# Reordering the first chunk's loads and issuing the first block's weight pieces from ScalarE's queue

## The diff under test

- The first chunk's `loads_beside` pieces (5 to 10), and pieces 3 and 4 ahead of the chunk, are now issued by ScalarE on its own queue (`load_piece(act, n)`), pieces 11 to 16 by SP at the end of its loop. Early piece 2 is issued one quad later. The quads beside which the high and low parts are made change with it; pieces 4 and 10 get their low part from Pool.
- The decays of quads 2, 3 and 4 of chunk 1 go to `x_raw`, free at that time, with semaphores of their own, and are issued early; the gates that `x_raw` receives later (`bring_gates(1)`) wait for quad 4 to be weighed.
- Beside hidden tile 0 VectorE weighs quad 0 of the next chunk behind `hidden_mult`, and no longer at the start of tile 1. This holds for all chunks.
- In the final chunk VectorE makes the two copies into `left` that ScalarE made between its copies into `x1T`.
- At the start the first load of `w1o_raw` is two DMAs with two semaphores, and `product_step(0, 0)` stands ahead of the mask's product.

The diff, with the moved body of `load_piece` cut:

```diff
@@ -215,17 +215,19 @@
         pieces += mx_third[0] + mx_third[1] + wo_half[:1] + mx_third[2] + wo_half[1:]
         N_PIECES = len(pieces)
 
-        early_loads = [[], [], [], [0], [], [1], [2], []]
+        early_loads = [[], [], [], [0], [], [1], [], [2]]
         early_hi = [[], [], [], [], [], [0], [1], [2]]
         early_lo = [[], [], [], [], [], [], [0], [1]]
-        loads_beside = [[], [3, 4, 5], [6], [7], [8], [9], [10], [11]]
-        loads_behind = [12, 13, 14, 15, 16]
-        hi_beside1 = [[3], [4, 5], [6], [7], [8], [9], [10], [11]]
-        hi_beside2 = [[12], [13, 14], [15], [16], [], []]
-        lo_beside1 = [[], [3, 4], [5, 6], [7], [8], [9], [10], []]
+        loads_ahead = [3, 4]
+        loads_beside = [[5], [], [6], [7], [8], [9], [10], []]
+        loads_behind = [11, 12, 13, 14, 15, 16]
+        hi_beside1 = [[], [3], [4, 5], [], [6], [7], [8], [9, 10]]
+        hi_beside2 = [[11, 12], [13], [14, 15], [16], [], []]
+        lo_beside1 = [[], [3], [5], [], [6], [7], [8], [9]]
         lo_beside2 = [[11], [], [15], [], [], []]
-        pool_behind = [12, 13, 14, 16]
-        pool_pieces = pool_behind
+        pool_within = [4]
+        pool_behind = [10, 12, 13, 14, 16]
+        pool_pieces = pool_within + pool_behind
         dve_pieces = [n for n in range(N_PIECES) if n not in pool_pieces]
 
         def piece_done(eng, n):
@@ -330,13 +332,24 @@
 
             return isinstance(c, int) and c == CHUNKS - 1
 
+        def aside(c, k):
+
+            return isinstance(c, int) and c == 1 and 2 <= k <= 4
+
+        def decay_loaded(c, k):
+
+            past = not isinstance(c, int) or c > 1 or k > 4
+            return once_loaded(c, k) - (16 * (2 - k % 2) if past else 0)
+
         def once_loaded(c, k):
 
             return 16 * (c * (QUADS // 2) + k // 2 + 1)
 
         def decay(c, k):
 
-            return decay0[:, k - 2, :] if isinstance(c, int) and c == 0 and k >= 2 else decay_s[:, k % 2, :]
+            if isinstance(c, int) and c == 0 and k >= 2:
+                return decay0[:, k - 2, :]
+            return x_raw[:, k - 2, :] if aside(c, k) else decay_s[:, k % 2, :]
 
         def c_parts(c):
 
@@ -383,31 +396,31 @@
+        def load_piece(eng, n):
+            kind, t, c0, w = pieces[n]
+            dst, sm = staged(n), stage_in[n % NSTAGE]
+            if n >= NSTAGE:
+                piece_done(eng, n - NSTAGE)
...
         @block.sync
         def _(sp):
-            def load_piece(n):
...
             def load_w3(t):
@@ -419,7 +432,9 @@
 
             def load_decay(c, k):
 
-                landed = decay_in[k] if isinstance(c, int) and c == 0 else quad_in[k % 2]
+                landed = decay_in[k] if aside(c, k) or isinstance(c, int) and c == 0 else quad_in[k % 2]
+                if aside(c, k):
+                    sp.wait_ge(s["turned"], 3)
                 sp.dma_start(decay(c, k), phi_d[c, k].partition_broadcast(P)).then_inc(landed, 16)
 
             def load_rows(c, k, rows):
@@ -442,9 +457,9 @@
                 sp.dma_start(qk_s[:, slot].rearrange("r a n -> r (a n)"), qkT[c, k]).then_inc(rows_in[slot], 16)
 
             def load_quad(c, k):
-                n = quad(c, k)
-                wait(sp, s["weighted"], n - 1)
-                load_decay(c, k)
+                if not aside(c, k):
+                    wait(sp, s["weighted"], quad(c, k - 4 if isinstance(c, int) and c == 1 and k in (5, 6) else k - 2) + 1)
+                    load_decay(c, k)
                 if not final(c):
                     load_keys(c, k)
 
@@ -494,6 +509,8 @@
                     sp.dma_start(f32(xT[half * REM:(half + 1) * REM, 2, 0, :]), y_d[c, 2 * P:MODEL, :]).then_inc(x_in[2], 16)
 
             def bring_gates(c):
+                if isinstance(c, int) and c == 1:
+                    sp.wait_ge(s["weighted"], quad(1, 4) + 1)
                 for u in range(2):
                     sp.dma_start(x_raw[:, u, :], ogT[c, u * P:(u + 1) * P, :]).then_inc(s["og_in"], 16)
                 for half in range(2):
@@ -559,7 +576,7 @@
                     sp.dma_start(e_d[1:CHUNKS].rearrange("c q (h t) -> (q h) c t", t=L),
                                  g_f[:, L:SEQ].rearrange("b (c t) -> b c t", t=L)).then_inc(s["e_out"], 16)
                 for n in early_loads[k]:
-                    load_piece(n)
+                    load_piece(sp, n)
             sp.wait_ge(s["phi_rest"], 16)
             sp.wait_ge(s["e_out"], 16)
 
@@ -575,41 +592,44 @@
                     load_stack(c + 1, k)
                     load_quad(c + 1, k)
                     load_values(c + 1, k)
-                    if first:
-                        for n in loads_beside[k]:
-                            load_piece(n)
                 if first:
+                    for k in range(2):
+                        load_fading(c + 1, k)
+                    load_decay(c + 1, 2)
                     stack_state(c)
                     load_stack(c + 1, 2)
-                for k in range(2):
-                    load_fading(c + 1, k)
+                    load_decay(c + 1, 3)
+                else:
+                    for k in range(2):
+                        load_fading(c + 1, k)
                 if last_stored:
                     store_group(c - 1)
                 if not first:
                     load_stack(c + 1, 2)
                 for k in range(2, QUADS):
                     load_quad(c + 1, k)
+                    if first and k == 2:
+                        load_decay(c + 1, 4)
                     if k >= 3:
                         ship(c + 1, k - 3)
                         load_fading(c + 1, k - 1)
                     if k + 1 < QUADS:
                         load_stack(c + 1, k + 1)
-                    if k == QUADS - 1:
+                    if k == QUADS - 1 and not first:
                         bring_gates(c + 1)
                     load_values(c + 1, k)
-                    if first:
-                        for n in loads_beside[k]:
-                            load_piece(n)
-                if first:
-                    for n in loads_behind[:2]:
-                        load_piece(n)
                 ship(c + 1, QUADS - 3)
                 load_fading(c + 1, QUADS - 1)
+                if first:
+                    load_piece(sp, loads_behind[0])
+                    bring_gates(c + 1)
                 ship(c + 1, QUADS - 2)
+                if first:
+                    load_piece(sp, loads_behind[1])
                 ship(c + 1, QUADS - 1)
                 if first:
                     for n in loads_behind[2:]:
-                        load_piece(n)
+                        load_piece(sp, n)
             body(0, False)
             with sp.Fori(1, CHUNKS - 2) as c:
                 body(c, True)
@@ -669,8 +689,10 @@
                 n, slot = quad(c, k), k % 2
                 if isinstance(c, int) and c == 0:
                     pool.wait_ge(decay_in[k], 16)
+                elif aside(c, k):
+                    pool.wait_ge(decay_in[k], 32)
                 else:
-                    pool.wait_ge(quad_in[slot], once_loaded(c, k))
+                    pool.wait_ge(quad_in[slot], decay_loaded(c, k))
                 d4 = decay(c, k).rearrange("p (h t) -> p h t", t=L)
                 pool.tensor_tensor(d4, d4, causal[:].unsqueeze(1).broadcast_to([P, HQ, L]), ALU.add).then_inc(s["masked"], 1)
 
@@ -702,6 +724,9 @@
                 mask(1, k)
                 weigh_keys(1, k)
                 set_ones(1, k)
+                if k == 3:
+                    for n in pool_within:
+                        piece_lo(pool, n)
             for n in pool_behind:
                 piece_lo(pool, n)
             with pool.Fori(2, CHUNKS - 1) as c:
@@ -941,7 +966,7 @@
                     pe.wait_ge(w3_in[t], 16)
                     pe.wait_ge(wout_in[t], 16)
                 if t == 0 and j == 1:
-                    pe.wait_ge(s["w3_second"], 16)
+                    pe.wait_ge(s["w3_second"], 32)
                 for i in range(4):
                     last = mm(product_bank(i)[:, 0:MODEL], w3_raw[:, t, j, i * P:(i + 1) * P],
                               w1o_raw[:, k, :], k == 0, k == AB_TILES - 1)
@@ -975,9 +1000,9 @@
             pe.wait_ge(s["warm_ok"], 1)
             for _ in range(WARM):
                 mm(ybank[:], hid[:, 0, 0:P], hid[:, 0, :], True, True)
+            product_step(0, 0)
             pe.wait_ge(s["mask_r"], 2)
             mm(acc[1][:], ident_r[:], causal_r[:].unsqueeze(1).broadcast_to([P, HQ, L]), True, False)
-            product_step(0, 0)
             pe.wait_ge(s["ident_ok"], 2)
             pe.wait_ge(s["stack_ok"], 3)
             turn_gates(ybank, 0, 0).then_inc(s["gt_ok"], 1)
@@ -1146,7 +1171,8 @@
                 copy(gm[:, i % 2, 0, :], hid[:, i % 2, :]).then_inc(s["gm_hi"], 1)
 
             act.dma_start(g_i[:], ig).then_inc(s["gates_in"], 16)
-            act.dma_start(w1o_raw[:, 0:W3_TILES, :], wout_rows[:, 0:W3_TILES, :]).then_inc(wout_in[0], 16)
```

(44 more changed lines are left out.)

## The program it belongs to

```python
def _attn_ref(q, k, v, i_gate, f_gate, o_gate):          # q, k, v, o_gate: 4 x 8 x 768 x 40
    ...
    for t in range(S):
        m_new = np.maximum(f_gate[:, :, t] + m, i_gate[:, :, t])
        f_stab = np.exp(f_gate[:, :, t] + m - m_new)
        i_stab = np.exp(i_gate[:, :, t] - m_new)
        m = m_new
        C = f_stab[:, :, None, None] * C + i_stab[:, :, None, None] * np.einsum('bhd,bhe->bhde', vt, kt)
        n = f_stab[:, :, None] * n + i_stab[:, :, None] * kt
        h_tilde = np.einsum('bhde,bhe->bhd', C, qt)
        denom = np.maximum(np.abs(np.einsum('bhd,bhd->bh', n, qt)[:, :, None]), 1.0)
        y[:, :, t] = 1.0 / (1.0 + np.exp(-o_gate[:, :, t])) * h_tilde / denom

def reference(...):
    x = attn_out.transpose(0, 2, 1, 3).reshape(3072, 320)
    x = (((x @ w1) * (x @ w2)) @ w3) @ w_out               # 320 -> 1024 -> 1024 -> 320
    h = np.maximum(np.maximum(x @ v1, x @ v2), x @ v3)     # 320 -> 768
    return h @ v_out                                       # 768 -> 320
```

## The kernel as it stood

| | before |
|---|---|
| time, median of 3 runs | 677.11 us (676.27 to 679.93) |
| the profiled execution's own time | 680.58 us |
| its span in the trace | 678.9 us |
| mean granted TensorE clock | 0.992 of full speed |
| PE (TensorE matmul) busy | 662.4 us (98%) |
| DVE (VectorE) busy | 424.4 us (63%) |
| ACT (ScalarE) busy | 291.8 us (43%) |
| POOL busy | 122.0 us (18%) |
| DMA moved | 81.21 MB, mean 120 GB/s |

### Its profile

One profiled execution on the slowest core, in us unless ns is written; L12 is line 12 of the kernel. 1 busy time (PEld: TensorE's weight loads), 2 busy tenths in 40 slices (PEclk: granted clock), 3 DMA queues, 4 the chain that ended last, 5 costly groups with the idle time before them and its releaser, 6 DMA issues.

```text
span 678.9 us, 10855 instructions
## 1 busy us (share of the span) xinstructions
PE 662.4 (98%) x3427; PEld 547.0 (81%) x3427; DVE 424.4 (63%) x690; ACT 291.8 (43%) x587; POOL 122.0 (18%) x163
## 2 busy tenths in 40 slices
PE   8989989999999999999999999999999999999997
PEld 6789767788888888888888888888888888888785
DVE  7568888766678755667755667754668745422423
ACT  1675655543555432545432545532545522322311
POOL 4443133133132102032102032101031000000000
PEclk9998989999999999999999999999999999999999
DMA  7887766547366226355316255317255211100001
GB/s 223 269 248 207 182 168 180 150 120 204 103 150 154 83 75 178 91 156 144 91 61 189 82 154 146 97 49 192 79 150 145 85 58 43 39 1 0 1 1 39
DMA packets 54453, 81.21 MB, mean 120 GB/s; under 512 B 6138, under 2 KB 29882, under 8 KB 54418
## 3 DMA queue, kind: packets, MB, share of 16 engines
q1 hardware_dynamic: 53906, 80.06, 42.4%
q10 hardware_dynamic: 512, 0.70, 0.3%
HBM read 69.96 MB, written 7.55 MB: 114 GB/s over the span
## 4 chain that ended last, share of the span: by engine, by line
PE 83%; DMA 6%; issue 4%; DVE 3%; ACT 2%; POOL 1%; SPq 1%; DVEq 0%; POOLq 0%; ACTq 0%
PE ring L720 51%; PE acc L720 22%; PE ybank L720 5%; PE sbank L720 3%; DMA stage<-in_wmax 2%; PE tbank L720 2%; DMA qk_s<-in_qkT 1%; DMA w1o_raw<-in_wout 1%; DMA phi_d<-g_phi 1%; DMA decay_s<-phi_d 1%; POOL decay_s L675 1%; DMA g_i<-in_ig 0%; DVE sc_s L1318 0%; ACT decay_s L1071 0%; DVE mx_lo L383 0%
## 5 line engine op out<-in xcount | busy, mean ns | idle before, releaser
L720 PE MATMUL ring<-x1T,mx_hi 128*128 128x512 f32 x432 | 151.5, 391 | 1.1 <-ACT x1T L1059 0.6
L720 PE MATMUL ring<-xT,ab_hi 128*128 128x512 f32 x384 | 138.5, 401 | 0.0
L1059 ACT ACTIVATE gm<-hid 128x512 fp32r<-128x512 f32 x84 | 53.1, 632 | 182.6 <-DVE hid L1439 114.3
L1420 DVE TENSOR_TENSOR gm<-hid,gm 128x512 fp32r<-128x512 f32 x84 | 73.7, 878 | 65.7 <-ACT gm L1059 65.7
L675 POOL TENSOR_TENSOR decay_s<-decay_s,causal 128x512 f32<-128x512 f32 x41 | 56.7, 1383 | 239.5 <-DMA decay_s<-phi_d 230.6
L720 PE MATMUL acc<-gm,wp 128*128 128x512 f32 x384 | 98.9, 400 | 0.4 <-DVE gm L1420 0.4
L720 PEld LDWEIGHTS ring<-x1T,mx_hi 128*128 128x128 f32 x432 | 81.1, 188 | 19.6 <-ACT left L1059 1.1
L1059 ACT ACTIVATE left<-ring 128x512 f32<-128x512 f32 x84 | 50.0, 595 | 89.7 <-PE ring L720 89.7
L720 PEld LDWEIGHTS acc<-gm,wp 128*128 128x128 f32 x384 | 71.4, 189 | 16.5 <-issue 0.5
L720 PE MATMUL ring<-x1T,mx_lo 128*128 128x512 f32 x216 | 84.1, 390 | 0.0
L720 PEld LDWEIGHTS ring<-xT,ab_hi 128*128 128x128 f32 x384 | 72.2, 188 | 14.4 <-DVE hid L1427 0.3
(11 more groups left out here) (174 smaller groups left out, 940.2 us busy)
## 6 DMA issues: line engine op xcount, KB each, us to landing
qk_s<-in_qkT SPq DMA_DIRECT2D x40, 480.0 KB, 7.0
decay_s<-phi_d SPq DMA_DIRECT2D x41, 256.0 KB, 4.1
vn_s<-in_vn SPq DMA_DIRECT2D x48, 84.0 KB, 4.5
w_raw<-in_w3T SPq DMA_DIRECT2D x7, 512.0 KB, 5.1
e_s<-e_d SPq DMA_DIRECT2D x40, 82.0 KB
y_d<-y_t SPq DMA_DIRECT2D x40, 80.0 KB
out_y<-stage SPq DMA_DIRECT2D x11, 256.0 KB, 2.2
xT<-r_d SPq DMA_DIRECT2D x35, 80.0 KB
```

The lines of the kernel that those rows point to most:

```text
L720: return pe.matmul(o, l, r, start=start, stop=stop)
L1059: return act.activation(o, i, ACT.Copy)
L1420: dve.tensor_tensor(gm[:, i % 2, 1, :], hid[:, i % 2, :], f32(gm[:, i % 2, 0, :]), ALU.subtract).then_inc(s["gm_ok"], 1)
```

## Timing with the edit

The kernel now needs 0.59% more time.

| | before | after |
|---|---|---|
| time, median | 677.11 us (676.18 to 679.93, 7 runs) | 680.67 us (679.83 to 686.4, 7 runs) |
| ratio to the kernel before | | 1.0059 (95% interval 1.0033 to 1.0086) |
| ratio, measured again beside the last experiment | | 1.0075 (1.0039 to 1.0111; 681.66 against 676.61 us) |
| the profiled execution's time / span | 680.58 / 678.9 us | 680.67 / 678.9 us |
| PE busy | 662.4 us (98%) | 658.1 us (97%) |

The change makes the kernel slower by 0.6%, 3.6 us by the medians. The profiled execution of the kernel before was above all seven timed ones, so the two spans are equal by accident; the pair of traces tells what waits came and went, and the repeated times tell what they are worth. The ratios of the first four experiments leave out one slow run of the kernel before, of 1327.6 us, among its 31.

What follows compares the result with a forecast made beforehand. The prediction took TensorE, busy for 98% of the span, to bound the kernel. It summed 677.1 - 4.8 (gap and clock) - 1.2 (final chunk) + 1.0 (ScalarE's issues) = 672.1 us, predicting 672 us, range 667.5 to 679.

Steps and rivals of the forecast that it cites:

- TensorE bounds the kernel, and only its gaps and the slow clock behind them can be won: Whole kernel: TensorE is busy for 98% of the span, so only its few gaps and lower-clock stretches can be won.
- The gap of 3.0 us at 91 us and 1.8 us of clock loss go: PE's wait for a quad's weighing: early decays in their own buffers remove gap and clock loss, 3.0 + 1.8 = 4.8 us.
- What is added is ScalarE's time for issuing DMAs, 1 us, and nothing else: Same stage as the gap: ScalarE issues ten or so DMAs, mostly in its idle time; 1 us taken off the gain.
- The change acts on one gap of the first chunk, and what it does at the start counts as nothing: Start and earlier weighing in the other chunks: counted as nothing, as PE is not waiting there.
- The final chunk gains 1.2 us, as two copies of 0.59 us leave ScalarE's path: Final chunk, path to the second block: VectorE makes two copies beside ScalarE, winning 1.2 us.
- ScalarE's issues cost 1 us: Same stage as the gap: ScalarE's own DMA issues, and being held for earlier pieces, cost 1 us.
- The way to slower is that ScalarE is held for pieces 11 and 12: Second block's first hidden tile: two late transfers of 6.22 us lose 12.4 us, giving about 683.5 us; slower by over 0.5%: 0.14.

Runs made afterwards that it cites:

- the last experiment: Only the first two fading loads split into 40 rows and 1 row, against the kernel before: 674.35 us, ratio 0.9955.
- the first four experiments: Changed kernel with state copies first, 676.53 us; with fading loads split, 672.27; with pieces 3 to 5 on SP, 678.87. Kernel before with fading loads moved ahead, 680.23.

## Looking back

### Why the prediction was wrong

The main cause of the measured outcome: the change moved two loads of 41 rows (the fading factors of quads 0 and 1, into `e_s`) ahead of the six copies of the first chunk's state. In the trace one of the 16 DMA engines fell behind the others and worked on alone (share 0.07, 26 GB/s), and the last state copy landed 13.9 us after its issue. TensorE stood for 9.4 us, and the half clock behind it cost about 2.0 us more, against gains of a few microseconds. With these two loads split in 40 and 1 rows, in the same order and with the same bytes, the wait was 0.2 us and the changed kernel took 672.3 us, 0.59% less than the kernel before, instead of 0.6 to 0.75% more.

Point by point:

- *TensorE bounds the kernel, and only its gaps and the slow clock behind them can be won.* Right, and it holds for losses too: the loss is one gap and its clock.
- *The gap of 3.0 us at 91 us and 1.8 us of clock loss go.* The gap did go, but that shows nothing for the new decay buffers: it also went when the two fading loads alone were moved in the kernel before, since TensorE then stood for the state first. Its cause was misread in the main. The prediction laid it to the order of SP's program and to a weight piece of VectorE's ahead of the weighing. That piece, 1.91 us, does stand in the chain directly ahead of the weighing. But the decay load concerned had been issued 10.4 us before it landed, against a median of 4.1 us for its kind, directly behind the same two 41-row loads. Splitting them in the kernel before, with no order changed, brought the landing to 5.4 us and the gap to 0.83 us, and the time to 674.35 us (ratio 0.9955). Pool's wait of 14.82 us for the decay was read as a wait for the issue; the issue itself at 73.04 us was not looked up.
- *What is added is ScalarE's time for issuing DMAs, 1 us, and nothing else.* This is the step that failed. The sum had no term for what the loads moved within SP's program now stand in front of: they were put at nothing without a reason. Moving the two fading loads alone ahead of the state copies, in the kernel before, took 680.2 us, 0.64% more than before: as much as the whole change. In the changed kernel the missing term measured 9.4 us of waiting and 2.0 us of clock.
- *The change acts on one gap of the first chunk, and what it does at the start counts as nothing.* TensorE also waited for keys and queries, at 49 us: 3.06 us in the profiled execution of the kernel before, with the granted clock at 0.52 behind it, and 0.78 us at full clock after the change. This gain was missed; without it the loss would have been larger.
- *The final chunk gains 1.2 us, as two copies of 0.59 us leave ScalarE's path.* The mechanism was right and the size near: 0.86 us by the two traces. Of the two copies TensorE had stood for 0.59 us.
- *ScalarE's issues cost 1 us.* No wait of TensorE is laid to the issues themselves. With pieces 3 to 5 issued by SP instead, the wait for the state was still 8.1 us and the time 678.9 us, so this queue is not the main reason for the loss. What did cost is a step beside it: piece 4's low part, now Pool's, held TensorE for 2.6 us in the kernel with the split. There Pool had first waited for values that landed late behind another 41-row load.
- *The way to slower is that ScalarE is held for pieces 11 and 12.* It was held, but only for 2.3 us for the output weights' piece, and the wait of TensorE laid to the second block's hidden tiles was 1.8 us in two pieces. The time rose by a route that the prediction did not name.

That the time predicted, 672 us, is what the changed kernel takes with the split is luck and no merit of the sum: most of that gain comes from the split itself (0.9955 in the kernel before), and the rest of the change, 0.9941 against 0.9955, is worth about 0.1%, which these intervals do not separate from nothing. Its gains in the first and the final chunk and its cost at piece 4 lie behind this small difference.

### What to carry to other kernels

Look at the row count of each DMA, and not only at its bytes: give it a count that divides over many engines, or split off the odd row. Here two of 40 such loads were split; the other 38 kept 41 rows, and what splitting them would bring was not tried. Before a load is moved forward in an issuing program, look at what then stands behind it, since here a transfer on one engine delayed that engine's share of every later one, and the state copies were there only when their last share was. In the profile the sign is a DMA share near 1/16 with an engine waiting, and a load that takes several times the median of its kind to land.

### What the runs showed of the hardware that was not expected

A single DMA engine moved 26 GB/s while it worked alone (share 0.07, 78 to 82 us of the changed kernel), against 264 GB/s for all of them a few microseconds earlier. 82 rows of 2,048 bytes, with weight pieces on ScalarE's queue beside them, put one engine 8.8 us behind the others, and 6.9 us without those pieces: the last state copy landed 13.9 us after its issue began with 41-row loads ahead of it, and 5.8 us with 40 + 1. The lateness is handed on: with the state copies moved ahead of the fading loads, a load behind those took 15.2 us. The Trainium skill, DMA: Bandwidth & Descriptors, section "Queues, rings and completion order", states that each engine works through its own ring in order and that completion is not in order over the DMAs of one issuing engine; these landings agree with the first part. TensorE's granted clock fell from 1.00 to 0.50 during the idle time and stayed there through the first microseconds of work after it, so a wait of 9.4 us was charged as about 11.4 us.
